# The seam between the dense layer and the experts: ranks one step sooner, slot tables and late lists handled apart, no stand-in additions, the list of further tiles in four parts

### What does this kernel compute?

```python
def reference(q, k, v, w_in, w_out, w_skip, w_gate, w1, w2):
    # attention, 4 x 8 heads, 576 positions, 64 wide;
    # heads 0-3: a local window of 32, heads 4-7: every 32nd position
    attn = softmax(where(mask[h], q @ k.T / 8, -1e9))
    x = heads_side_by_side(attn @ v)               # 2304 x 512
    # dense layer, 512 -> 2048 -> 512
    h = x @ w_in
    x = (h * sigmoid(1.702 * h)) @ w_out
    # routed layer, 8 experts, 512 -> 1024 -> 512
    out = x.copy()
    do = (x @ w_skip) > 0
    xc = x[do]
    probs = softmax(xc @ w_gate)
    e_idx = argmax(probs)
    for e in range(8):
        m = e_idx == e
        y[m] = probs[m, e] * (relu(xc[m] @ w1[e]) @ w2[e])
    out[do] = xc + y
    return out
```

### What was edited?

For the last dense tile, the ranks of the tile before it are formed at step 9 and not 10. The slot tables of expert 0 and expert 1 are loaded by two transfers at different places, with the first gather waiting for the first alone. The additions in front of statically known gathers and scatters are left out (both counters are set to their later values once); those inside the loop over further tiles stay. On all engines the order of work around the last gating changes: the high and low parts of the first half of `h` come sooner, two of the down blocks are multiplied before `list_late(0)`, the count of rows per expert is formed later. Fewer chunks of the next weights are split ahead of the rest rows' split. `find_more_tiles` is cut into four parts, run in tiles 2 to 5.

```diff
-        FIRST_NEXT = 6
-        META_TILE = 2
+        NEXT_HI, NEXT_LO = 6, 4
+        META_TILES = range(2, 6)
...
+        def rank_step(t):
+            return RANK_STEP - 1 if isinstance(t, int) and t == NT - 1 else RANK_STEP
...
+            nc.gpsimd.memset(tick[0:1, 0:1], 0.0).then_inc(waits_taken, E * EH)
+            nc.gpsimd.memset(tick[0:1, 2:3], 0.0).then_inc(gather_waits_taken, E + 1)
...
                 pool.wait_ge(slots_done, t + 1)
-                take_waits(t)
...
-            with pool.Fori(BT, NT) as t:
+            for t in range(BT, NT):
                 scatter_slots(t - 1)
...
-                take_gather_waits(t + EH - 1)
+                if not isinstance(t, int):
+                    take_gather_waits(t)
...
-                take_waits(NT + t * EH + h)
+                if not isinstance(t, int):
+                    take_waits(t * EH + h)
...
-                take_gather_waits(h)
...
-            for e in range(2):
-                pool.dma_start(gather_slots[e][:, :, :], slot_table[e * N:e * N + 2 * P, :].rearrange("(h p) c -> p h c", p=P)).then_inc(first_slots_in, 16)
+            load_slots(gather_slots[0], 0, first_slots_in)
             pool.wait_ge(x2_stored, 32 * (NT - 1))
-            pool.wait_ge(first_slots_in, 32)
+            pool.wait_ge(first_slots_in, 16)
             gather_first(0, gather_slots[0][:, 0, 0:1])
+            load_slots(gather_slots[1], N, first_slots_in)
             pool.wait_ge(last_x2_stored, 32)
...
             gate_exp(NT - 1)
+            split_h_hi(0, 0, 0)
             expert_hi(0, 0, EARLY_CH + 2)
             relu(0, 0, 1)
             expert_hi(0, 0, EARLY_CH + 3)
-            split_h_hi(0, 0, 0)
             split_h_hi(0, 0, 1)
...
-            expert_lo(0, 0, EARLY_CH + 1)
-            dve.wait_ge(first_slots_in, 32)
-            nc.vector.tensor_copy(late_empty[:, 0:1], gather_slots[0][:, 1, 0:1])
-            nc.vector.tensor_copy(late_empty[:, 1:3], gather_slots[1][:, :, 0])
+            split_h_lo(0, 0, 0)
             dve.wait_ge(rank_done, NT)
             gate_slots(NT - 1, prank_in(px2[1]))
...
+            expert_lo(0, 0, EARLY_CH + 1)
+            dve.wait_ge(list_done, 1)
...
+            split_h_lo(0, 0, 1)
+            expert_lo(0, 0, EARLY_CH + 2)
+            dve.wait_ge(list_done, 2)
...
+            expert_lo(0, 0, EARLY_CH + 3)
+            nc.vector.memset(py[1][:, :], 0.0).then_inc(py_cleared, 1)
             dve.wait_ge(slots_done, NT)
...
-            for ch in range(FIRST_NEXT):
+            for ch in range(NEXT_LO):
                 expert_lo(1, 1, ch)
             xe_split_lo(0, 0, [1])
...
-                if isinstance(t, int) and t == META_TILE:
-                    find_more_tiles()
+                if isinstance(t, int) and t in META_TILES:
+                    find_more_tiles(META_TILES.index(t))
                 next_lo(9, 10, 11, 12, 13, 14, 15)
...
-            e_up(0, 0, 0, 1, range(1, KD - 1))
+            e_up(0, 0, 0, 1, range(1, 2))
+            transpose_h(0, 0, 0)
+            e_up(0, 0, 0, 1, range(2, KD - 1))
             gate_ranks(NT - 1, px2[1])
             e_up(0, 0, 0, 1, range(KD - 1, KD))
-            transpose_h(0, 0, 0)
+            e_down(0, 0, 0, 0, range(2))
             transpose_h(0, 0, 1)
             list_late(0)
-            e_down(0, 0, 0, 0)
+            e_down(0, 0, 0, 0, range(2, FPO))
             list_late(1)
-            e_down(0, 0, 0, 1)
+            e_down(0, 0, 0, 1, range(FPO - 1))
             first_transposes(1)
+            e_down(0, 0, 0, 1, range(FPO - 1, FPO))
```

More of the change, by code:

```diff
@@ L798, in _ @@
                 pool.wait_ge(rows_stored[1], (total >> 1) * (16 * EH))
-                take_waits(NT + total * EH)
+                take_waits(total * EH)
                 pool.wait_ge(rows_stored[0], ((total + 1) >> 1) * (16 * EH))
@@ L957, in _ @@
             expert_hi(0, 0, EARLY_CH + 3)
-            split_h_hi(0, 0, 0)
             split_h_hi(0, 0, 1)
-            for ch in range(FIRST_NEXT):
+            for ch in range(NEXT_HI):
                 expert_hi(1, 1, ch)
@@ L969, in routed_tile @@
                 if is_first(t):
+                    next_hi(NEXT_HI)
                     relu(t, 1, 0)
-                    next_hi(*range(FIRST_NEXT, 9))
+                    next_hi(*range(NEXT_HI + 1, 9))
                     relu(t, 1, 1)
                     split_h_hi(t, 1, 0)
+                    next_hi(9)
                     split_h_hi(t, 1, 1)
                     xe_split_hi(t + 1, 1 - p)
-                    next_hi(*range(9, ECH))
+                    next_hi(*range(10, ECH))
                     return
@@ L1164, in tile @@
                         copy_logits(t - 1, ph[s % 2])
-                    if not is_first(t) and s == RANK_STEP:
+                    if not is_first(t) and s == rank_step(t):
                         copy_ranks(t - 1, ph[s % 2])
@@ L1188, in tile @@
                         slots_out(t - 1, ranks)
-                    if last and s == RANK_STEP:
+                    if last and s == rank_step(t):
                         dve.wait_ge(slots_done, t)
@@ L1231, in _ @@
             expert_lo(0, 0, EARLY_CH)
+            dve.wait_ge(first_slots_in, 32)
+            nc.vector.tensor_copy(late_empty[:, 0:1], gather_slots[0][:, 1, 0:1])
+            nc.vector.tensor_copy(late_empty[:, 1:3], gather_slots[1][:, :, 0])
             dve.wait_ge(logits_done, NT)
@@ L1245, in _ @@
             slots_out(NT - 1, prank_in(px2[1]))
+            expert_lo(0, 0, EARLY_CH + 1)
+            dve.wait_ge(list_done, 1)
+            nc.vector.tensor_tensor(late_slots[:, 0:1], plist_in(pxT[0])[:, 0:1], late_empty[:, 0:1], ALU.add).then_inc(late_slots_done, 1)
+            dve.wait_ge(second_slot_done, 1)
+            for j in range(TJ):
+                last = nc.vector.tensor_scalar(in_late[:, j, P:3 * P], slot_no[:, :], second_slot[:, j:j + 1], None, ALU.is_equal)
+            last.then_inc(in_late_done, 1)
+            split_h_lo(0, 0, 1)
+            expert_lo(0, 0, EARLY_CH + 2)
+            dve.wait_ge(list_done, 2)
+            nc.vector.tensor_tensor(late_slots[:, 1:3], plist_in(pxT[0])[:, 1:3], late_empty[:, 1:3], ALU.add).then_inc(late_slots_done, 1)
+            expert_lo(0, 0, EARLY_CH + 3)
+            nc.vector.memset(py[1][:, :], 0.0).then_inc(py_cleared, 1)
             dve.wait_ge(slots_done, NT)
@@ L1267, in _, with find_more_tiles @@
             xe_split_lo(0, 0, [1])
-            def find_more_tiles():
-                made = [2]
+            meta_links = [2]
+            def find_more_tiles(part):
                 def link(ins):
-                    made[0] += 1
+                    meta_links[0] += 1
                     ins.then_inc(meta_chain, 1)
[L1275 to L1282, removed]
-                tiles3 = tiles_f[:, :].unsqueeze(1)
[L1284 to L1306, removed]
@@ new lines, in link @@
+                    dve.wait_ge(meta_chain, meta_links[0])
+                tiles3 = tiles_f[:, :].unsqueeze(1)
+                if part == 0:
+                    nc.vector.memset(counts[:, E:E + 1], 0.0)
+                    link(nc.vector.tensor_scalar_add(ov_counts[:, :], counts[:, 0:E], -float(ET)))
+                    nc.vector.tensor_tensor(count_steps[:, :], counts[:, 1:E + 1], counts[:, 0:E], ALU.subtract)
+                    link(nc.vector.scalar_tensor_tensor(passed[:, :, :], tile_no[:, :, :], float(ET),
+                                                        ov_counts[:, :].unsqueeze(1).broadcast_to([1, T1, E]), ALU.mult, ALU.is_lt))
+                    link(nc.vector.tensor_reduce(tiles_f[:, :], passed[:, :, :].rearrange("a t e -> a e t"), AX.X, ALU.add))
+                    link(nc.vector.tensor_tensor(cum3[:, :, :], upto[:, :, :], tiles3.broadcast_to([1, E, E]), ALU.mult))
@@ new lines, in find_more_tiles @@
+                if part == 1:
+                    link(nc.vector.tensor_reduce(cum[:, :], cum3[:, :, :], AX.X, ALU.add))
+                    link(nc.vector.tensor_tensor(passed[:, :, :], tile_no[:, :, :],
+                                                 cum[:, :].unsqueeze(1).broadcast_to([1, T1, E]), ALU.is_ge))
+                    nc.vector.tensor_reduce(meta_f[:, 0:T1], passed[:, :, :], AX.X, ALU.add)
+                    nc.vector.tensor_tensor(counted[:, :, :], passed[:, :, :],
+                                            count_steps[:, :].unsqueeze(1).broadcast_to([1, T1, E]), ALU.mult)
+                    link(nc.vector.tensor_tensor(passed_tiles[:, :, :], passed[:, :, :], tiles3.broadcast_to([1, T1, E]), ALU.mult))
@@ new lines, in find_more_tiles @@
+                if part == 2:
+                    nc.vector.tensor_reduce(here[:, :], counted[:, :, :], AX.X, ALU.add)
+                    link(nc.vector.tensor_reduce(before[:, :], passed_tiles[:, :, :], AX.X, ALU.add))
+                    nc.vector.tensor_scalar(meta_f[:, T1:2 * T1], meta_f[:, 0:T1], float(N), float(ET), ALU.mult, ALU.add)
```

(44 more changed lines are left out.)

### What did one profiled run look like?

One profiled execution on the slowest core, in us unless ns is written; L12 is line 12 of the kernel. 1 busy time (PEld: TensorE's weight loads), 2 busy tenths in 40 slices (PEclk: granted clock), 3 DMA queues, 4 the chain that ended last, 5 costly groups with the idle time before them and its releaser, 6 DMA issues. The chain is left out here.

```text
span 712.7 us, 13052 instructions
## 1 busy us (share of the span) xinstructions
PE 662.6 (93%) x4457; PEld 566.4 (79%) x4458; DVE 392.0 (55%) x1374; ACT 356.6 (50%) x1025; POOL 170.1 (24%) x204
## 2 busy tenths in 40 slices
PE   3889999999999999999999999999978989897993
PEld 3568888888888889899889898988856767686772
DVE  4767774556456434343343342435655887687862
ACT  4778766656656433333333333334442764656650
POOL 5335421232223102000010010100305453055431
PEclk9999999999999999999999999999988999999997
DMA  7448635323321240102002001012335764676630
GB/s 255 155 132 261 215 103 169 104 78 128 108 73 40 77 165 22 69 1 89 1 1 88 0 30 59 0 60 69 94 119 167 238 226 143 216 248 215 216 129 13
DMA packets 45154, 81.53 MB, mean 114 GB/s; under 512 B 6594, under 2 KB 10690, under 8 KB 45088
## 3 DMA queue, kind: packets, MB, share of 16 engines
q1 hardware_dynamic: 41360, 75.01, 32.1%
q0 software_dynamic: 3184, 4.64, 2.2%
q10 hardware_dynamic: 544, 1.05, 0.4%
HBM read 65.06 MB, written 17.47 MB: 116 GB/s over the span
## 5 line engine op out<-in xcount | busy, mean ns | idle before, releaser
L1427 PE MATMUL ph<-x_hi,w_hi 128*128 128x256 f32 x576 | 165.9, 288 | 1.2 <-DVE x_lo L1066 1.2
L1161 DVE SCALAR_TENSOR_TENSOR gated<-gated,ph 128x256 f32<-128x256 f32 x144 | 60.6, 421 | 188.2 <-ACT gated L897 188.1
L1427 PE MATMUL ph<-x_lo,w_hi 128*128 128x256 f32 x576 | 160.5, 279 | 0.0
L1427 PE MATMUL ph<-x_hi,w_lo 128*128 128x256 f32 x576 | 160.4, 278 | 0.0
L1440 PE MATMUL px<-w_hi,g_hi 128*128 128x512 f32 x288 | 118.0, 410 | 0.0
L1427 PEld LDWEIGHTS ph<-x_hi,w_hi 128*128 128x128 f32 x576 | 108.2, 188 | 8.3 <-issue 3.3
L1440 PE MATMUL px<-w_hi,g_lo 128*128 128x512 f32 x288 | 114.0, 396 | 0.0
L1440 PE MATMUL px<-w_lo,g_hi 128*128 128x512 f32 x288 | 113.3, 394 | 0.0
L1427 PEld LDWEIGHTS ph<-x_lo,w_hi 128*128 128x128 f32 x576 | 108.7, 189 | 3.6
L1427 PEld LDWEIGHTS ph<-x_hi,w_lo 128*128 128x128 f32 x576 | 108.7, 189 | 0.0
L897 ACT ACTIVATE gated<-ph 128x256 f32<-128x256 f32 x144 | 54.9, 381 | 102.3 <-PE ph L1427 102.3
(11 more groups left out here) (216 smaller groups left out, 1062.9 us busy)
## 6 DMA issues: line engine op xcount, KB each, us to landing
w_raw<-we SPq DMA_DIRECT2D x64, 256.0 KB, 3.5
more_raw<-we SPq DMA_DIRECT2D x64, 256.0 KB, 4.3
w_raw<-wf SPq DMA_DIRECT2D x32, 256.0 KB, 3.7
vs<-vw SPq DMA_DIRECT2D x16, 384.0 KB, 3.2
qs<-qT SPq DMA_DIRECT2D x16, 288.0 KB, 4.0
ks<-kT SPq DMA_DIRECT2D x16, 288.0 KB, 4.6
xT_dram<-x_stage SPq DMA_DIRECT2D x16, 288.0 KB, 3.1
x_lo<-xT_dram SPq DMA_DIRECT2D x8, 512.0 KB, 3.5
```

Source lines behind the costliest of these rows:

```text
L1161: nc.vector.scalar_tensor_tensor(gated[s % 2][:, :], gated[s % 2][:, :], 1.0, ph[s % 2][:, 0:TT], ALU.add, ALU.mult).then_inc(gated_done, 1)
L1427: last = nc.tensor.matmul(ph[f % 2][:, 0:TT], up_w(w, k, f), x[p][:, k, :], start=(at == 0 and n == 0), stop=(at == KD - 1 and n == 2))
```

### How long did it take before?

| | |
|---|---|
| time, median of 3 runs | 712.0 us (707.68 to 713.35) |
| profiled execution: time, span | 714.29 us, 712.7 us |
| TensorE busy in the span | 662.6 us (93%) |
| VectorE busy | 392.0 us (55%) |
| ScalarE busy | 356.6 us (50%) |
| GpSimd busy | 170.1 us (24%) |
| mean granted TensorE clock over the span | 0.980 |
| granted clock, 510 to 520 us | 1.00 |
| granted clock, 520 to 550 us, each 10 us | 0.83 |
| granted clock, 570 to 580 us | 0.83 |
| granted clock, 600 to 620 us | 0.91 |

### What was predicted before the run?

TensorE, busy 93% of the span, was taken to bound the kernel, so only its idle time could be won. Seam 4.5, list 3.5 and additions 3.1 summed to 11.1 us, giving 701 us, range 695 to 708.

### What happened to the run time?

Run time went down by 1.0%.

The changed kernel takes 701.78 us (median of 4 runs, 700.35 to 703.45) where the kernel before takes 710.15 us (4 runs, 707.68 to 713.35): ratio 0.990, 95% interval 0.9871 to 0.993. That is 7.1 us by the ratio and 8.4 us by the medians. In the profiled executions the span fell from 712.7 to 700.0 us.

A forecast was written before the change was run, and what follows sets the result against it.

The forecast's parts named there:

- the seam: Where the dense layer ends and the first expert begins: ending three TensorE waits wins up to 4.5 us.
- The third wait: TensorE's 1.60 us for expert 0's rest rows should end through the earlier late gather with two chunks fewer.
- the clock: Granted clock fell to 0.83 where TensorE had been idle; fewer gaps may give 1 to 3 us more.
- the additions: A 4.17 us stand-in addition on GpSimd before the next tile's gather; without it TensorE's 3.1 us gather wait goes.
- the strongest way to no gain: VectorE's hold moves the 4.17 us into GpSimd's indirect transfer while the seam's gaps reopen; then 709 us.
- the list of further tiles: 4.4 us on VectorE leads to TensorE's 4.3 us relu_h wait; in four parts some 3.5 us come back.
- the two terms: List in four parts, 3.5 us back, and stand-in additions left out, 3.1 us, both in the experts' tiles.

### Why was the prediction right, and where its terms were off?

**The direction and the time.** The prediction said 701 us, from a sum of 11.1 us. The kernel takes 701.78 us, but that is 8.4 us less by the medians, and 7.1 us by the ratio of 0.990. The prediction's 701 us was reckoned from a first median of 712.0 us; with one more run of the kernel before it was 710.15. The closeness in us is in part luck: two of the three terms of the sum were too large.

**The main cause, and a term that was right: the seam.** The seam is the stretch in which the dense layer ends and the first expert begins. The step was that ranks a step sooner, a slot table of its own for the first gather and the new order of work end three waits of TensorE of 1.85, 1.07 and 1.60 us, 4.5 us in all. With nothing but the new seam the kernel before went from 709.16 to 704.42 us (ratio 0.9935, 4.6 us); with the seam of before put back, the changed kernel kept only 0.0031 of its 0.0100 (707.39 us). So the seam is the main cause and about two thirds of the gain. It has two halves, the order of work around the last gating (alone 0.9976) and the earlier first gather (alone 0.9974), and within their intervals the two add up.

In its parts the step was less right, and that its 4.5 us meet the measured 4.6 is in part luck. The third wait is not gone, it is 1.52 us, and TensorE's idle time in the seam fell by 3.4 us (from 5.2 to 1.8), not by 4.5. The rest rows' first matmul comes 6.4 us earlier in the profiled executions; the other 3.0 us are the clock, as the same 115 matmuls kept TensorE busy for 21.5 us at a granted clock of 0.87 before and for 18.5 us at 1.00 after. The prediction had the clock at 1 to 3 us beside the sum. How much of it the change gives is not shown: with the seam of before and the rest of the change, TensorE waited 1.38 us for the first gather and the clock over the seam was 1.00 all the same. And the rank step was not needed to end the first wait: with the ranks back at step 10 TensorE did not wait for the first gather. The gather was then issued 3.3 us ahead of the last matmul before the transposes, as against 1.9 us in the kernel before and 2.3 us with only the additions left out and the list in parts; so in these traces most of that came with the table of its own and the new order.

**The step that failed: the additions.** The prediction took the 4.17 us that a one-element addition stood on GpSimd for its cost and counted 3.1 us for leaving the additions out. With the additions put back the kernel took 702.45 us (ratio 0.9896, as against 0.990 without them), no difference that the intervals can tell. Nor did TensorE's waits of this kind go: from 552 us on it waited 3.8 us for gathers and 2.5 us for `xe_lo`, the low part of the gathered rows, before, and 2.6 and 3.4 us after, 6.3 us as against 6.0. GpSimd is held while VectorE works through its last seven subtractions of a tile, and the instruction that starts early in that run is held with it: before, an addition from 646.82 to 650.99 us beside a run from 646.65 to 650.94; after, a scatter for 4.78 us, which began at 566.21 us beside a run from 565.84 to 570.14, or a gather for 4.35 us. When each subtraction waited for the one before it to end, these two took 1.16 and 1.46 us (and that kernel 706.83 us, slower than the changed one). The prediction did name this, as the strongest way to no gain, and that mechanism came true; it did not reach the time of 709 us that was put with it, as the seam's gain stayed. The Trainium skill, "SBUF — State Buffer", section "Who interferes with whom", says that a VectorE instruction with two inputs in SBUF contends with a GpSimd instruction that reads SBUF; the subtraction has `w_raw` and `w_hi` as inputs, and the held addition agrees. The same section infers that such a subtraction would not hold up a transfer's descriptors, and there the measurement decides: the indirect scatter took 4.78 us beside the run and 1.16 us where the run had gaps. Which part of a transfer's work on GpSimd was held, no run separates.

**A term that was mis-sized: the list of further tiles.** The prediction said that the 4.4 us of VectorE in one piece are behind the longest wait of TensorE (4.3 us) and that four parts of 1.1 us give 3.5 us back. In one piece again, the changed kernel took 704.12 us against 701.78; by the ratios (0.9912 and 0.990) that is 0.9 us, within the uncertainty of both. Taken together the two terms are excluded: with the seam of before kept, additions out and list in parts gave 2.2 us, at most 3.6, where the sum had 3.5 + 3.1 = 6.6. The work is the same, and the trace suggests that in the experts' tiles it lies in a chain (rows' sums, list, subtractions, load of weights, split, `relu_h`) with no slack for even 1.1 us. TensorE's wait for `relu_h` was 4.27 us once; cut in four it was 1.17, 1.06 and 1.5 us in three tiles, 3.8 us. The cut did something else too: with the list in one piece each trace has five holds of GpSimd of some 4 us, and with the list in four parts three. As the cut and the two holds together went with 0.9 us, that is one more sign that a hold costs little.

**What stays open.** Without the seam, the additions left out and the list in parts gave 2.2 us together (interval 0.8 to 3.6), while taken out of the changed kernel one by one they gave nothing and 0.9 us. The intervals allow both, and no run separates them further. Nor was it found why the median with the ranks at step 10 was 704.19 us, when its trace shows the same way to the rest rows (20.25 us). And the traces don't settle when the clock falls: it was low behind waits for the first gather of 1.85 and 2.76 us and not behind one of 1.38 us, but with the first gather alone brought forward it was 0.93 over the seam with no such wait.

### What carries over to other kernels?

A long time on an instruction that does next to nothing can be a hold and not a cost; look at what the other engines do between its start and its end before you count on its removal, for the next instruction may be held in its place. Work on an engine that the chain goes through at every tile is not hidden by cutting it up unless there is slack for the parts. At a seam between two phases the waits that the busiest engine has for a first transfer and for a neighbour's small work do add up. Compare such a stretch by its idle time and its clock apart: here two executions with the same order of work at the seam, one of each of two kernels, differed by 3 us through the clock.

### What did the runs show of the hardware?

An unbroken run of seven fp32 subtractions from SBUF on VectorE (4.30 us) held a one-element addition on GpSimd for 4.17 us and an indirect scatter for 4.78 us. Where it is not held the addition took 0.18 us and the transfer about 1.05 us. The hold lasted over the whole run, through six ends of instructions, and a wait of each subtraction for the one before let the scatter through in 1.16 us, at the price of 0.74 us for the run. Not every transfer was held: in the changed kernel a gather at 588.22 us, 0.49 us into the next such run, took 1.13 us. What decides it was not tried.

Executions of one kernel differed in their mean granted clock, and their times went with it in part: of twelve executions of the kernel whose subtractions wait for one another, the fastest had 702.78 us at a clock of 0.990 and the slowest 710.9 us at 0.979, but another at 0.979 had 706.29 us. While the clock was low, matmuls of 512 columns started every 0.42 to 0.43 us and not every 0.22 to 0.24 us:

```profile
650.26 0.63 PE L1541 MATMUL pe_h<-w_lo,xe_hi 128*128 128x512 f32 x1
650.68 0.63 PE L1541 MATMUL pe_h<-w_hi,xe_lo 128*128 128x512 f32 x1
...
655.58 0.39 PE L1541 MATMUL pe_h<-w_hi,xe_lo 128*128 128x512 f32 x1
655.80 0.40 PE L1541 MATMUL pe_h<-w_hi,xe_hi 128*128 128x512 f32 x1
```

These are of the changed kernel, behind an idle time of 3.44 us. It is the step between the two levels of TensorE's clock, 1.2 and 2.4 GHz. The Trainium skill, "TensorE: Matmul & The Clock Gate", section "What's actually happening", says that the clock is one of these two, set by how busy TensorE has just been; the lines above agree, with matmuls 0.42 us apart while the clock was low and 0.22 us apart behind that.
